# Scaling each dense tile on its own, preparing the first two under the last expert product, and measuring w_out in an expert slot

**Profiler page.** One profiled execution on the slowest core, in us unless ns is written; L12 is line 12 of the kernel. 1 busy time (PEld: TensorE's weight loads), 2 busy tenths in 40 slices (PEclk: granted clock), 3 DMA queues, 4 the chain that ended last, 5 costly groups with the idle time before them and its releaser, 6 DMA issues.

```text
span 766.4 us, 21612 instructions
## 1 busy us (share of the span) xinstructions
PE 703.8 (92%) x7972; PEld 514.2 (67%) x7973; DVE 505.5 (66%) x915; ACT 311.7 (41%) x546; POOL 164.1 (21%) x220
## 2 busy tenths in 40 slices
PE   7988978768799989999999998698999999999998
PEld 5666656656476757777777776386777677777775
DVE  7789988886676848676675867575577553333332
ACT  3665676840333523433341533143433542212221
POOL 2567785311111110201111111132221000000000
PEclk8898995879899999999999999899999999999999
DMA  9942112535746564737365556545323200000001
GB/s 213 245 114 71 43 36 76 195 125 167 194 151 192 171 198 125 231 90 271 90 189 167 178 187 183 178 134 144 82 48 75 56 15 2 28 27 27 14 30 42
DMA packets 109313, 92.05 MB, mean 120 GB/s; under 512 B 82833, under 2 KB 82833, under 8 KB 109265
## 3 DMA queue, kind: packets, MB, share of 16 engines
q1 hardware_dynamic: 57776, 59.51, 24.9%
q10 hardware_dynamic: 47056, 17.46, 10.4%
q0 software_dynamic: 4432, 14.43, 6.7%
HBM read 65.95 MB, written 15.47 MB: 106 GB/s over the span
## 4 chain that ended last, share of the span: by engine, by line
PE 43%; DVE 25%; issue 9%; ACT 7%; DVEq 6%; SPq 3%; DMA 2%; POOL 2%; ACTq 2%; POOLq 0%
DVE w_abs L1386 8%; PE PT_ps L858 4%; PE PT_ps L860 3%; PE PT_ps L859 3%; DVE w_ring L1421 3%; PE SO_ps L847 3%; PE SO_ps L845 3%; PE SO_ps L846 3%; ACT w_ring L1025 3%; PE O_ps L858 3%; PE O_ps L859 3%; PE O_ps L860 3%; PE S_ps L845 3%; PE S_ps L846 3%; PE S_ps L847 3%
## 5 line engine op out<-in xcount | busy, mean ns | idle before, releaser
L845 PE MATMUL S_ps<-xT,w_ring 128*128 128x128 f16 x832 | 140.8, 219 | 7.1 <-DMA xT<-x_split 3.7
L845 PE MATMUL SO_ps<-xT,w_ring 128*128 128x128 f16 x832 | 140.7, 219 | 1.7 <-ACT xT L1125 1.5
L847 PE MATMUL S_ps<-xT,w_ring 128*128 128x128 f16 x832 | 140.8, 219 | 0.0
L846 PE MATMUL S_ps<-xT,w_ring 128*128 128x128 f16 x832 | 140.8, 219 | 0.0
L846 PE MATMUL SO_ps<-xT,w_ring 128*128 128x128 f16 x832 | 140.7, 219 | 0.0
L847 PE MATMUL SO_ps<-xT,w_ring 128*128 128x128 f16 x832 | 140.7, 219 | 0.0
L1025 ACT ACTIVATE w_ring<-stages,w_scale 128x1024 f32 (+1 forms) x80 | 85.7, 1137 | 122.6 <-DVE w_scale L1406 73.2
L1421 DVE SCALAR_TENSOR_TENSOR w_ring<-stages,w_scale,w_ring 128x1024 f32 (+1 forms) x80 | 97.7, 1279 | 4.5 <-ACT w_ring L1025 3.3
L1386 DVE TENSOR_REDUCE w_abs<-stages 128x1 f32<-128x4096 f32 x18 | 79.5, 4419 | 22.5 <-issue 22.5
L845 PEld LDWEIGHTS S_ps<-xT,w_ring 128*128 128x128 f16 x832 | 81.4, 98 | 11.7 <-issue 5.2
L858 PE MATMUL PT_ps<-w_ring,h_hi 128*128 128x512 f16 x208 | 80.9, 389 | 8.2 <-DVE h_lo L1620 8.2
(11 more groups left out here) (321 smaller groups left out, 1245.3 us busy)
## 6 DMA issues: line engine op xcount, KB each, us to landing
stages<-in_moe_w SPq DMA_DIRECT2D x14, 2048.0 KB, 9.0
y_sorted<-y_sb ACTq DMA_DIRECT2D x28, 256.0 KB
stages<-in_moe_w SPq DMA_DIRECT2D x8, 512.0 KB, 3.6
stages<-in_moe_w_in SPq DMA_DIRECT2D x2, 2048.0 KB, 9.0
stages<-in_moe_w_out SPq DMA_DIRECT2D x2, 2048.0 KB
x2T<-in_q SPq DMA_DIRECT2D x16, 192.0 KB, 3.5
x2T<-in_k SPq DMA_DIRECT2D x16, 192.0 KB, 3.8
stages<-in_v SPq DMA_DIRECT2D x16, 192.0 KB, 3.8
```

The lines of the kernel that those rows point to most:

```text
L845: pe.matmul(h, w_hi_c, xT[parity][:, c, :], start=(c == 0), stop=False)
L846: pe.matmul(h, w_hi_c, xT[parity][:, DC + c, :], start=False, stop=False)
L847: last = pe.matmul(h, w1_v2[:, ring, 1, c, f * P:(f + 1) * P], xT[parity][:, c, :], start=False, stop=(c == DC - 1))
```

**Old kernel.**

| what | before |
|---|---|
| median of 3 runs | 769.61 us (767.49 to 770.29) |
| profiled execution's own time | 768.15 us |
| its span | 766.4 us |
| busy: PE, DVE, ACT, POOL | 703.8, 505.5, 311.7, 164.1 us |
| granted clock of PE, 490 to 495, 495 to 500, 500 to 505 us | 0.74, 0.58, 1.00 |
| PE busy in 440 to 480 us | 36.76 of 40.00 us |
| PE busy in 520 to 530 us | 7.64 of 10.00 us |
| PE busy in 540 to 640 us | 98.53 of 100.00 us |

**Task.**

```python
# N = 1536 tokens, D = 512, E = 8 experts, F = 1024; dense block 512 -> 2048 -> 512
for e in range(E):
    for k in range(2):
        mask = top2[:, k] == e
        h = np.maximum(x[mask] @ w1[e], 0.0)
        out[mask] += top2_w[mask, k, None] * (h @ w2[e])
...
h = x @ w_in
g = h * (1.0 / (1.0 + np.exp(-h)))
return g @ w_out
```

**Change tried.**

- Each dense tile gets its own scale. DVE takes the largest absolute value of the combined tile, POOL reduces it, and DVE works out the scale with seven operations on one column. The largest value of each slot's result is no longer taken, nor the reduction over all of them.
- w_out's first half is measured, scaled and split in the second slot of the last expert (in its first slot if it has fewer than three), not after the last slot.
- The rows of tiles 0 and 1 are gathered as soon as the slots that hold them are stored. DVE and ACT prepare the two tiles in the turn after the last slot, and both are turned by transposing DMAs. Tile 2 follows in the code after them.
- The 64 filler matmuls and the turning on PE are left out. PE, POOL and ACT also skip the body of slots and prefetches past the last one used.

```diff
@@ POOL @@
+            def reduce_x(t):
+                pool.wait_ge(x_maxed, t + 1)
+                pool.partition_all_reduce(x_all[:, t % 2:t % 2 + 1], x_abs[:, t % 2:t % 2 + 1], P, ABSMAX).then_inc(x_reduced, 1)
...
+            def gather_early():
+                pool.wait_ge(need_known, 1)
+                for pair in range(2):
+                    upto_slot = bounded(pool, T_NEED, pair, SLOTS)
+                    pool.wait_ge(y_stored, 16 * upto_slot + 32)
+                    pool.sem_inc(pool_marks, 1)
+                    if pair == 0:
+                        pool.wait_ge(ys_cleared, 16)
+                        gather_y(0)
+                        gather_y(1)
+                        reduce_x(0)
+                        reduce_x(1)
+                    else:
+                        gather_y(2)
...
+                    with pool.If(w_out_here == 1):
+                        reduce_weights(1, E)
@@ PE @@
-            for n in range(KEEP_WARM):
-                pe.matmul(H_ps[0][:, 0, 0:2 * P], warm[:, 0:P], warm, start=True, stop=True)
-            turn_x2(0, 0)
-            pe.wait_ge(w_lo[0], E + 1)
...
-            up_tile(0, 0, 0, True, {5: turn_second_x2})
+            pe.wait_ge(w_lo[0], E + 1)
+            up_tile(0, 0, 0, True)
@@ ACT @@
+                w_out_here = entry(act, T_WOUT, s)
+                with act.If(w_out_here == 1):
+                    split_hi(1, E, w2_ring[:, E % 2, 0, :])
...
             def slot(s, parity):
                 phase = entry(act, T_PHASE, s)
                 with act.If(phase == 2):
                     hidden(s, parity)
-                    turn_rows(s + 2, parity)
+                    ahead = entry(act, T_PHASE, s + 2)
+                    with act.If(ahead == 2):
+                        turn_rows(s + 2, parity)
+                with act.If(phase == 1):
+                    turn_x2(0, 0)
                 with act.If(phase >= 1):
                     take_y(s - 1, 1 - parity)
+                with act.If(phase == 1):
+                    turn_x2(1, 1)
@@ DVE @@
             def slot(s, parity):
...
+                    unscale(s, parity, e)
                     with dve.If(first == 1):
                         measure_weights(0, e + 1)
                     with dve.If(last == 1):
                         measure_weights(1, e + 1)
-                    if not (isinstance(s, int) and s == 0):
-                        measure_y(s - 1)
-                    unscale(s, e)
                     with dve.If(first == 1):
                         split_lo(0, e + 1, other)
                     with dve.If(last == 1):
                         split_lo(1, e + 1, other)
+                    w_out_here = entry(dve, T_WOUT, s)
+                    with dve.If(w_out_here == 1):
+                        measure_weights(1, E)
+                        split_lo(1, E, E % 2)
+                        unscale_half(0)
                 if not (isinstance(s, int) and s == 0):
                     with dve.If(phase == 1):
-                        measure(1, E)
-                        measure_y(s - 1)
-                        dve.wait_ge(y_maxed, s + 1)
-                        dve.tensor_reduce(one(Y_ABS), y_abs[:], X, ALU.max).then_inc(small_maxed, 1)
+                        first_tiles()
...
+            def combine(t, parity):
+                dve.wait_ge(y_gathered[parity], 16 * t + 32 - 16 * parity)
+                dve.tensor_scalar(x2s[parity], y_pair[parity][:, 0, :], gates[:, 0, ds(t, 1)], None, ALU.mult)\
+                    .then_inc(x2_step, 1)
+                dve.wait_ge(x2_step, t + 1)
+                dve.scalar_tensor_tensor(x2s[parity], y_pair[parity][:, 1, :], gates[:, 1, ds(t, 1)], x2s[parity], ALU.mult,
+                                         ALU.add).then_inc(combined, 1)
+                dve.wait_ge(combined, t + 2)
+                dve.tensor_reduce(x_abs[:, parity:parity + 1], x2s[parity], X, ALU.max, apply_absolute_value=True)\
+                    .then_inc(x_maxed, 1)
+
+            def scale_x2(t, parity):
+                tmp, here = x_tmp[:, parity:parity + 1], x_now[:, parity:parity + 1]
+                dve.wait_ge(x_reduced, t + 1)
+                dve.tensor_single_scalar(tmp, x_all[:, parity:parity + 1], TINY, ALU.max).then_inc(x2_pow_step, 1)
...
+                dve.reciprocal(tmp, here).then_inc(x2_pow_step, 1)
+                dve.tensor_copy(x_pow[:, ds(t, 1)], here)
+                dve.tensor_scalar(h_unscale[:, 0, ds(t, 1)], here, 2.0 ** -26, w_pow[:, 0, E:E + 1], ALU.mult, ALU.mult)
+                dve.tensor_scalar(y_unscales[:, 0, ds(t, 1)], here, wy_pow[:, 0:1], None, ALU.mult)
+                dve.wait_ge(x2_pow_step, 3 * t + 3)
+                dve.tensor_scalar(x2_scale[:, parity:parity + 1], tmp, 2.0 ** 13, None, ALU.mult).then_inc(x2_scaled, 1)
...
+            def first_tiles():
+                dve.wait_ge(wy_ready, 1)
+                combine(0, 0)
+                scale_x2(0, 0)
+                hi_x2(0, 0)
+                lo_x2(0, 0)
+                combine(1, 1)
+                scale_x2(1, 1)
+                hi_x2(1, 1)
+                lo_x2(1, 1)
...
             def first_half(t, parity):
                 silu(0, t, parity)
                 keep_turned(t + 1, 1 - parity)
                 if not isinstance(t, int) or t < NT - 2:
                     combine(t + 2, parity)
+                    scale_x2(t + 2, parity)
+                    lo_x2(t + 2, parity)
```

More of the change, by code:

```diff
@@ L172, in build @@
         target = sb("target", [P, E + HALVES], F32)
-        y_part = sb("y_part", [P, 1], F32)
+        y_part = sb("y_part", [P, 2], F32)
         y_unscale = sb("y_unscale", [P, E + 1], F32)
-        this_unscale = sb("this_unscale", [P, 1], F32)
+        this_unscale = sb("this_unscale", [P, 2], F32)
+        x_abs = sb("x_abs", [P, 2], F32)
+        x_all = sb("x_all", [P, 2], F32)
+        x_tmp = sb("x_tmp", [P, 2], F32)
+        x_now = sb("x_now", [P, 2], F32)
+        x2_scale = sb("x2_scale", [P, 2], F32)
+        x_pow = sb("x_pow", [P, NT], F32)
+        h_unscale = sb("h_unscale", [P, HALVES, NT], F32)
+        y_unscales = sb("y_unscales", [P, HALVES, NT], F32)
+        wy_pow = sb("wy_pow", [P, HALVES], F32)
+        need_part = sb("need_part", [P, 2], F32)
+        need_all = sb("need_all", [P, 2], F32)
         wg = sb("wg", [P, DC, 2 * E], F32)
@@ L216, in build @@
         s_cmp = carve(COLS * E).rearrange("p (s e) -> p s e", e=E)
-        s_tab = sb("s_tab", [P, 5, COLS], F32)
+        s_tab = sb("s_tab", [P, 6, COLS], F32)
+        e_mid = sb("e_mid", [P, E], F32)
         phase_b = sb("phase_b", [P, COLS], F32)
-        table = sb("table", [P, 7, COLS], I32)
-        T_EXPERT, T_FIRST, T_LAST, T_PHASE, T_USED, T_PARITY, T_OTHER = range(7)
+        table = sb("table", [P, 9, COLS + 3], I32)
+        T_EXPERT, T_FIRST, T_LAST, T_PHASE, T_USED, T_WOUT, T_PARITY, T_OTHER, T_NEED = range(9)
         rows = [xT_g[n][:].rearrange("p c t -> p (c t)") for n in range(2)]
@@ L242, in build @@
         y_sum = x_sb[:].rearrange("p a b c -> p (a b c)").rearrange("p (t n) -> p t n", n=DM)
+        x2s = [x2[:], y_sum[:, NT - 2, :]]
+        x2_splits = [x2_split[:], y_sum[:, NT - 1, :].bitcast(F16)]
         S_ps = [pb(f"S_ps{n}", [P, 2, 512], F32) for n in range(2)]
@@ L306, in build @@
         h_done, h_hi_ready, h_lo_ready = sem("h_done"), sem("h_hi_ready"), sem("h_lo_ready")
-        y_done, y_ready, y_stored, y_maxed = sem("y_done"), sem("y_ready"), sem("y_stored"), sem("y_maxed")
+        y_done, y_ready, y_stored, wy_ready = sem("y_done"), sem("y_ready"), sem("y_stored"), sem("wy_ready")
         y_gathered = [sem(f"y_gathered{n}") for n in range(2)]
         combined, x2h_ready, x2l_ready = sem("combined"), sem("x2h_ready"), sem("x2l_ready")
-        turned2, xT2_ready, h2_done = sem("turned2"), [sem(f"xT2_ready{n}") for n in range(2)], sem("h2_done")
+        xT2_ready, h2_done = [sem(f"xT2_ready{n}") for n in range(2)], sem("h2_done")
         h2_hi_ready, h2_lo_ready, y2_done, y2_ready = sem("h2_hi_ready"), sem("h2_lo_ready"), sem("y2_done"), sem("y2_ready")
@@ L315, in build @@
         out_ready, out_stored = sem("out_ready"), sem("out_stored")
[L318 to L321, removed]
+        V_ABS, G_ABS = 0, 1
+        V_ALL, G_ALL = 3, 4
+        V_POW, G_POW = 6, 7
+        X_SCALE, G_SCALE = 9, 10
         G_UNSCALE, TMP = 12, 13
-        H_UNSCALE, Y_UNSCALE = 14, 16
         def one(n):
@@ L485, in _ @@
             pool.memset(y_pair[0][:, 0, :], 0.0).then_inc(zeros_ready, 1)
[L486 to L492, removed]
+            pool.sem_inc(w_reduced[0], 1)
+            pool.sem_inc(w_reduced[1], 1)
+            def reduce_x(t):
+                pool.wait_ge(x_maxed, t + 1)
+                pool.partition_all_reduce(x_all[:, t % 2:t % 2 + 1], x_abs[:, t % 2:t % 2 + 1], P, ABSMAX).then_inc(x_reduced, 1)
             def reduce_weights(kind, e):
@@ L566, in _, with gather_y, slot @@
```

(128 more changed lines are left out.)

52 lines of the change are left out of this document (22 added, 30 removed).

**Predicted.** The prediction took three stretches to matter: the transition (4 us gained), the slots (2.5 gained) and the first dense half, where DVE's sequence meets PE's pace (5 lost). From 769.6 us that gave 768 us, range 758 to 777.

**Effect.** The edit cost 4.7% of the run time.

| what | before | after |
|---|---|---|
| median of all runs | 770.2 us (10 runs) | 806.83 us (9 runs) |
| ratio after to before | | 1.047, 95% interval 1.0446 to 1.0493 |
| span of the profiled execution | 766.4 us | 806.6 us |

A few executions of both kernels were disturbed and longer (up to 817.74 us); the ratio is made without them.

What follows compares the result with a forecast made beforehand.

Steps and rivals of the forecast that it cites:

- the sum: Whole kernel: 769.6 us before, less 4 (transition), less 2.5 (slots), plus 5 (first dense half), giving 768 us.
- 2 to 3 us back: Slots: each loses a DVE reduction that lay in the sequence of the measuring slots, a gain of 2 to 3 us.
- add 2.5 us to DVE's sequence for a tile: First dense half: reduction, POOL round trip and seven small operations, about 2.5 us a tile, ahead of the transposing DMA.
- net of slack: First dense half: four pairs of tiles hold a measurement or a split; estimated loss 5 us after slack.
- 11 us at worst: First dense half: measuring pairs without any slack cost about 11 us, time 775 us; slower by over 0.5% had chance 0.27.
- a plain tile still fits: First dense half: PE needs some 10.4 us a tile, so DVE's longer sequence for a tile without measurement fits.
- wrong sign: Transition from the slots to the dense block: forecast as a gain of about 4 us together.
- 8 to 9 were forecast: Transition: about 11 us of DVE work before the last slot's h_lo puts the last down product 8 to 9 us later.
- the first dense product 2 us earlier than before: Transition: first dense matmul near 503 us, against 504.8 before, after DVE's first tile near 497.5 and a 5.56 us DMA.

**Why the prediction was wrong.**

The forecast was 768 us (758 to 777): no change that counts. It was 806.83 us.

- **The main cause was not in the sum at all.** The change lets DVE read, in each of the 28 slots, a flag from a table in memory and branch on it, to find the slot in which w_out is measured. That costs 18.5 us: with w_out's work put back behind the last slot and the flag gone the kernel took 783.35 us, and with nothing but DVE's read and an empty branch added to that, 801.81 us. The same reads on ACT and POOL cost nothing that can be measured (782.26 us). The forecast counted only work in the slots (a 0.7 us reduction removed in each) and gave them 2 to 3 us back. DVE's work in them did fall by 12.7 us, but the stretch of the slots took 18.1 us longer, 13.4 of which DVE's read makes by itself.
- **How 0.66 us a slot gets through.** DVE is the late engine around the two slots of an expert in which weights are measured. With the read, the second of them has the low part of its hidden activations (h_lo) later, and PE waits 5.37 us for it in the expert looked at, against 1.19 without. After such a wait the granted clock is at 0.5 to 0.85 in 5 us windows, where it stays at 1.00 without, and the first matmuls of 512 columns start 0.43 us apart and not 0.22. The Trainium skill, "TensorE: Matmul & The Clock Gate", says in Part 1 that the array runs at 1.2 GHz when idle and at 2.4 GHz when busy, and the trace agrees in these two levels. Of the 13.4 us that the read adds in the slots, 10.4 are more idle time of PE and 3.0 more busy time, for the same matmuls.
- **An order that looked free was not.** The two small operations for a slot's unscale factor, 0.6 us, were moved ahead of the measurement. Behind it they had lain in DVE's wait for ACT. Moved back alone, they brought the kernel to 795.75 us, 11.1 less. The forecast read the diff's removal of a reduction there and not this move. The two costs of the slots overlap: with the flag gone the slots took 242.8 us, with both gone 241.5, with only the order put back 249.5, and with the whole change 260.0. So the flag costs 17.2 us there behind the new order, but 8.1 behind the old one, and the new order alone costs 1.3. About half of the slots' loss is there only because the two came together.
- **The first dense half: right mechanism, wrong size.** The forecast had the own scale add 2.5 us to DVE's sequence for a tile (it was 2.2) and made of it 5 us "net of slack", 11 us at worst (which gives 774 us by its own terms, where it says 775). The stretch took 17.4 us longer. Without the own scale for tiles 2 to 11 it took 15.4 us less, and the kernel 789.4 us, 17.4 less. The step that failed is "a plain tile still fits". It compared DVE's time per tile with PE's. But DVE and ACT wait for each other in a loop (high part, low part, issue of the transposing DMA, next sigmoid, activation), which took 8.75 us for a plain tile before (566.95 to 575.70) and 11.07 after (596.50 to 607.57), over PE's 10.4. A tile with a measurement took 12.72 us already before (530.62 to 543.34), also over PE's 10.4, so there was no slack in those, and the short plain tiles had made up for them. Eight tiles by 2.2 us is the whole loss, although DVE idled for 7 us in some of them. PE idled for 13.2 us in the stretch and was granted 0.92 of its clock, against 1.00 before.
- **The transition: right wait, wrong sign.** As forecast, w_out's work in the second of three slots made the last product wait. But the product came 12.2 us later than before, counted from the measurement of the last expert's second matrix, where 8 to 9 were forecast, and PE waited 8.70 us for its input. The forecast then had the first dense product 2 us earlier than before. Counted in the same way it came 4.7 us later: DVE waited another 4.30 us for the gathered rows, which the forecast did not have, and PE worked at 0.5 to 0.56 of its clock after both waits. Moving w_out's work behind the last slot gave 4.75 us back in this stretch.
- **Does it add up?** 18.5 (the read on DVE, with the new order in place), about 5 (w_out's work in its slot with the other engines' reads, 806.83 less 801.81) and 17.4 (own scale) make 41 us for 36.6 measured. The rest of the change gains a little: with the three costs undone (flag and w_out, order, own scale) it is at 760.72 us, 9 us faster than before. Of the 5.9 us by which the two spans differ, 5.2 lie ahead of the first mark, in the first slots. What in the change gains (early gathers, transposing DMAs, no fillers, no reduction per slot, skipped slots) was not taken apart.

**What to carry to other kernels.**

When an engine paces a loop, count the reads, branches and waits of its program as work: a flag needed once should not be asked for in every turn, or be read where the engine waits anyway. Small operations belong into an existing wait: here 28 pairs with 0.42 us of busy time, some 12 us in all, cost 11.1 us once they were moved out of one. And for two engines that wait for each other in turn, compare the whole loop, DMA issue included, with the pace of the third, not each engine's busy time.

**What the runs showed of the hardware.**

- In the kernel with DVE's added read, 116 reads of a number from the table took DVE's sequencer 0.31 us each in the median (0.30 at the least, 0.97 at the most), and the 28 compare-and-branch instructions of the empty branch 0.06 us. The Trainium skill, "Advanced Engine Details and Errata", Control Flow Timing, gives about 108 ns for a compare-and-branch; the profile of this run shows 56 ns. The read is the dear part.
- Such reads are hidden while the engine has a long operation under way. The Trainium skill, "Perfetto Trace Analysis", DVE / Act Engine Instruction, says that the sequencer is ready for the next instruction once it has pushed one into the wait queue. The rows agree: behind the 4.9 us split in the expert looked at the next slot's h_lo started without idle time in the kernel without the flag, and with 0.28 us (DVE's read added) and 0.73 us (the whole change) with it. Behind the short h_lo, with four reads in the code, DVE idled for 1.3 to 2.3 us in the changed kernel, put down to issue.
- 18.5 us from 28 reads and branches is 0.66 us each. The read and its branch themselves are 0.31 and 0.06 us, about 10 us together by an estimate from these two; the rest is the waits and the lower clock that they bring on in PE.
